# The narrow body of a two-way branch placed first, the wide one behind it

### Which function is being tuned?

```python
x = attn(q, k, v, a_re, a_im)         # (2, 8, 768, 48), a gated recurrence
x = x.transpose(0, 2, 1, 3).reshape(1536, 384)
# mixture of experts: N, D, E, F = 1536, 384, 8, 1024, capacity 384
expert_idx = np.argmax(x @ w_gate, axis=1)
# each expert takes its first `capacity` tokens: disp[e, counts[e]] = x[i]
h = np.maximum(np.einsum('ecd,edf->ecf', disp, w1), 0.0)
y = np.einsum('ecf,efd->ecd', h, w2)
x = gate_w * y[expert_idx, pos]       # zero for tokens beyond capacity
# bilinear stage: w_a, w_b (384, 1536), w_out (1536, 384)
out = (x @ w_a * (x @ w_b)) @ w_out
```

### What does the change do?

The condition of the branch is turned round and its two bodies change places. What each body does, and the marks that other engines wait for, stay as they were.

```diff
             start, seen = pe.n, dict(pe.seen)
-            with nc.tensor.If(n > PART):
-                body(CAP)
+            with nc.tensor.If(n <= PART):
+                body(PART)
             pe.n, pe.seen = start, dict(seen)
             with nc.tensor.Else():
-                body(PART)
+                body(CAP)
             pe.seen = seen
```

### Where does the old version spend its time?

How to read it: one execution, slowest core, us unless ns; L and a number is a source line. 1 busy time by engine, 2 the same in 40 slices (tenths; PEclk the granted TensorE clock), 3 DMA queues, 4 the chain that set the end, 5 groups by cost and what they waited for, 6 DMA issues and landing times.

```text
span 583.6 us, 10187 instructions
## 1 busy us (share of the span) xinstructions
PE 539.6 (92%) x3744; PEld 480.0 (82%) x3745; DVE 369.4 (63%) x898; ACT 291.7 (50%) x679; POOL 51.2 (9%) x63
## 2 busy tenths in 40 slices
PE   0499697789999999999999999999999999999996
PEld 0277365589999988999999998888888888888885
DVE  5998999979889888888888886444322122122121
ACT  5656448656556567787777775343231221312212
POOL 1000000001121232000000000430020000200002
PEclk9967699999999999999999999999999999999999
DMA  8999012599323136567755639720010000100001
GB/s 319 267 390 349 3 61 103 163 236 306 101 66 89 38 109 218 187 219 256 256 201 196 241 122 114 160 81 1 1 54 1 0 1 0 56 1 1 1 0 54
DMA packets 46321, 73.27 MB, mean 126 GB/s; under 512 B 16520, under 2 KB 38792, under 8 KB 45384
## 3 DMA queue, kind: packets, MB, share of 16 engines
q1 hardware_dynamic: 44360, 67.97, 38.1%
q0 software_dynamic: 1920, 4.75, 2.5%
HBM read 55.76 MB, written 16.97 MB: 125 GB/s over the span
## 4 chain that ended last, share of the span: by engine, by line
PE 79%; DVE 9%; DMA 5%; ACT 5%; issue 1%; POOL 0%; SPq 0%; DVEq 0%; ACTq 0%; POOLq 0%
PE psum L1359 26%; PE psum L1332 12%; PE psum L1165 10%; PE psum L1108 10%; PE psum L886 4%; DMA region<-x_rows 3%; PE psum L279 3%; PE psum L701 3%; PE psum L837 3%; PE psum L280 3%; PE psum L888 2%; DVE region L424 2%; DVE queries L424 1%; PE psum L483 1%; DMA raw<-w 1%; DVE region L371 1%
## 5 line engine op out<-in xcount | busy, mean ns | idle before, releaser
L1374 DVE TENSOR_TENSOR ga<-ga,psum 128x512 f32<-128x512 f32 x36 | 24.8, 688 | 129.7 <-PE psum L1359 129.7
L1378 ACT ACTIVATE gh<-ga 128x512 fp32r<-128x512 f32 x36 | 22.8, 632 | 82.0 <-DVE ga L1374 82.0
L1372 ACT ACTIVATE ga<-psum 128x512 f32<-128x512 f32 x36 | 21.5, 598 | 73.5 <-PE psum L1359 73.5
L279 PE MATMUL psum<-region,ident 128*128 128x384 f32 (+1 forms) x42 | 26.6, 729 | 31.9 <-ACT region L289 22.6
L1108 PE MATMUL psum<-xh,w1h 128*128 128x224 f32 x192 | 52.9, 275 | 2.1 <-DVE yl L1210 2.1
L1165 PE MATMUL psum<-hh,w2h 128*128 128x224 f32 x192 | 53.8, 280 | 0.0
L1108 PE MATMUL psum<-xh,w1l 128*128 128x224 f32 x192 | 52.7, 275 | 0.0
L1108 PE MATMUL psum<-xl,w1h 128*128 128x224 f32 x192 | 52.7, 274 | 0.0
L1165 PE MATMUL psum<-hh,w2l 128*128 128x224 f32 x192 | 52.6, 274 | 0.0
L1165 PE MATMUL psum<-hl,w2h 128*128 128x224 f32 x192 | 52.6, 274 | 0.0
L1332 PE MATMUL psum<-woh,gh 128*128 128x384 f32 x144 | 48.3, 335 | 0.4 <-DVE gl L1380 0.4
(11 more groups left out here) (198 smaller groups left out, 1453.3 us busy)
## 6 DMA issues: line engine op xcount, KB each, us to landing
raw<-w SPq DMA_DIRECT2D x14, 1536.0 KB, 6.7
sorted_x<-region SPq DMA_DIRECT2D x8, 579.0 KB, 13.6
queries<-qk SPq DMA_DIRECT2D x4, 1152.0 KB, 26.6
xrow<-sorted_x SPq DMA_DIRECT2D x7, 579.0 KB, 6.8
region<-x_rows SPq DMA_DIRECT2D x14, 288.0 KB, 3.7
queries<-w SPq DMA_DIRECT2D x2, 1536.0 KB, 15.1
x_rows<-region SPq DMA_DIRECT2D x5, 576.0 KB, 3.3
region<-a SPq DMA_DIRECT2D x2, 1152.0 KB, 9.4
```

Of the source, the lines that this page charges most:

```text
L279: nc.tensor.matmul(x, ident[:], x0[:, cut], start=True, stop=False)
L1372: m = act.done(ss.activation(ga[f % 2][:], ba[:, 0:TT], ACT.Copy))
L1374: m = dve.done(tt(ga[f % 2][:], ga[f % 2][:], bb[:, 0:TT], ALU.mult))
L1378: m = act.done(ss.activation(gh[f % GB3][:], ga[f % 2][:], ACT.Copy))
```

### How long did it take before?

| what | value |
|---|---|
| median of three runs | 582.36 us (581.29 to 585.05) |
| profiled execution, its time | 584.83 us |
| profiled execution, its span | 583.6 us |
| TensorE matmuls, busy | 539.6 us, 92% of the span |
| VectorE, busy | 369.4 us, 63% |
| ScalarE, busy | 291.7 us, 50% |
| TensorE's share of the chain that ended last | 79% |
| instruction fetches, queue q8 | 27 packets, 0.44 MB |

### Faster or slower?

The edit hardly moved the run time (-0.42%).

The changed kernel took 581.02 us in the median of 12 runs, the kernel before 582.25 us in 12 runs beside it. The ratio is 0.9958 (95% interval 0.994 to 0.9975): 0.42% or 2.4 us faster, where a loss of about 1 us had been forecast as likeliest. The two medians themselves lie only 1.2 us apart. Disturbed runs, in which the clock was lower, are left out of every ratio but not of the medians; one profile, that of the kernel without a branch, fell in such a run, with a lower clock ahead of the expert stage, so only its expert stage is read.

The account below looks back on a forecast made before the run. TensorE was taken to set the pace in the expert stage. Loop jumps 0 us, new holes up to +4 us and the old hole perhaps -2 us summed to likeliest about +1 us: 583.2 us, between 580.4 and 587 us.

Parts of the forecast that it names:

- a loss of about 1 us: Whole kernel: code met for the first time changes the time by -2 to +4 us, likeliest about +1 us.
- TensorE sets the pace, every expert takes the narrow body, and branches in the loop are hidden: Expert loop: trips of 16.72 to 16.73 us without holes, all matmuls 224 columns wide, jumps behind queued matmuls: 0 us.
- The rival: Loop: end-of-body jumps find nothing queued, 12 passes at 2.06 us, giving 607 us; slower by over 1% had chance 0.08.
- The idle 2.06 us ahead of the first trip's first layer is a fetch behind a jump, not a wait for VectorE: First trip's first layer: split weights were done by 231.64 us, so the 2.06 us hole was read as code fetch.
- The jump now stands at the end of the body before, to code equally far away, so most of the hole should remain: First trip's first layer: most of the 2.06 us hole stays; it may go, 2 us less.
- One or two new holes, up to 4 us, where the first expert's jump and the last one's move: First expert's jump moves behind its layer, last expert's ahead of the final stage: perhaps new holes, at most about 4 us.

### Why was the prediction wrong?

**The main cause.** The kernel before had one branch instruction, the jump over the wide first layer in the first trip of the loop, that took 3192 ns where most others took about 210 ns: its target had not been fetched, and one instruction fetch came in meanwhile. TensorE ran out of queued matmuls and stood idle for 2.06 us. In the changed kernel no branch takes over 323 ns and the hole is gone, which is most of the 2.5 us by which the expert stage got shorter and of the 2.4 us that the ratio gives (0.9958, 0.994 to 0.9975). But the order of the two bodies is not what decides it. With the old order kept and all TensorE code moved by 64 or 128 instructions the kernel gained the same (ratios 0.9953 and 0.9963, longest branch 358 and 373 ns); moved by 256 the stalled branch of 2887 ns and the hole came back (0.9995); and the new order moved by 170 instructions got a stalled branch of 3777 ns and was slower than the kernel before (1.0045, 1.0019 to 1.0071). The change helped by luck: it happened to put a jump's source and target elsewhere among blocks of 256 instructions.

- **TensorE sets the pace, every expert takes the narrow body, and branches in the loop are hidden: right.** A trip took 16.73 us in both kernels, and the same with no branch at all. The sequencer deals with branches while matmuls issued earlier still run, and a taken one takes 0.21 us of its time. The rival, 12 jumps exposed in the loop at 2.06 us each, or 607 us, did not come.
- **The idle 2.06 us ahead of the first trip's first layer is a fetch behind a jump, not a wait for VectorE: right.** The branch of 3192 ns, begun at 231.3 us, shows it, and the hole goes and comes with the place of the code while VectorE's work stays the same.
- **"The jump now stands at the end of the body before, to code equally far away, so most of the hole should remain": wrong.** This is the step that failed. It took the length of the skip as what costs. The skips stayed long; what counts is whether the target has been fetched when the jump is reached, and that hangs on where source and target lie, which moved by a whole body. Of the 16 skips one stalled before and none after. The old hole went whole: 2.06 us, and 2.5 us of the stage with what hung on it. The prediction had its 2 us only as the edge of its sum.
- **One or two new holes, up to 4 us, where the first expert's jump and the last one's move: wrong here.** The trace has 0.17 us at the loop's entry and nothing at the end. The first expert's jump had not fallen in a wait for data before, as the prediction says: it began at 213.6 us, took 370 ns, and matmuls of the stage ahead ran until 215.04 us. In the profiled executions of all seven kernels with a branch, the only branches that stalled stood in the first trip, between its second and its first layer; the jumps of the first expert took at most 373 ns and those behind the loop at most 342 ns. Whether another place in the blocks would make one of them stall was not tried.

The measured median, 581.02 us, lies within the 580.4 to 587 us of the forecast (a sum of up to +4 us gives 586.4, not 587), and within 1% was the likeliest class, but the ratio is clear of 1 on the side that was not expected. That the median falls into the range bears out no step: it does so because the range reached down to the loss of the whole hole.

The page "Runtime: NRT & Kernel Launch" of the Trainium skill, section "Instruction fetch mechanics", says that instructions are refilled in 16 KiB blocks of 256 instructions, and that a taken branch whose target is not in the window forces a DMA fetch first. The runs agree: the stall came back after a move by 256 instructions and not after 64 or 128, and one fetch of 16384 bytes fell in the 3192 ns of the stalled branch. By that rule, the question for this diff was in which block each target lies, and not how long a skip is.

What stays open is by which rule the next fetch is started. All seven kernels with a branch fetched a block 16.7 to 17.1 us after the first expert's first matmul. In four of them a branch waited for it. With the code moved by 64 instructions, the last fetch before the jump at 227.9 us had begun at 221.7 us, and the jump took 333 ns; the next fetch, at 229.1 us, held nothing up. The new order moved by 170 instructions began its stalled branch at 227.7 us and the fetch only at 229.0 us, and no run tells what it waited for until then. The runs show that the position decides. Shifts other than these were not tried.

### What carries over to other kernels?

When an edit only reorders or moves code around branches and the time moves by 2 or 3 us, look first at the longest branch instruction and the instruction fetches inside it, and move the unchanged code by 64 and 128 instructions before the new order is given the credit. A gain of this kind belongs to the layout as a whole and can be lost by the next edit ahead of it. Idle time that the profile puts down to an engine whose work nobody waits for may come from the engine's own sequencer, the part that reads its code: its branches stand in the rows of the line that writes the branch, not among the busy instructions.

### What did the runs show of the hardware?

- A hole of 2 us can cost as much again. After a hole of 2.87 us (the new order moved by 170 instructions), in which TensorE ran no matmul, the granted clock was 0.50 to 0.55 for the next three stretches of 2 us, which is the level of 1.2 instead of 2.4 GHz, and the layer behind took 11.35 instead of 8.04 us; after a hole of 1.76 us (the old order moved by 256 instructions) the layer took 9.92 us, and 9.93 us after the hole of 1.7 us with the change in the second layers alone, where the clock was 0.63 and 0.52 in the two stretches of 2 us behind it. Behind the 2.06 us of the kernel before, in its profiled execution, the clock stayed at 1.00 and the layer took 8.29 us. So the same code in the same place of its blocks cost 2.06 us plus 0.25 us in one execution, and, moved by 256 instructions, 1.76 us plus 1.9 us in the other, each counted against the 8.04 us of a layer further on.
- In the kernel before, a branch in the loop took 208 to 216 ns from the second trip on, mostly 208, where it jumped over the wide body ahead of the narrow one. In the new order the median is 130 ns, half of them short ones of 64 ns and up that fall through into the narrow body, half of them jumps at its end, in the loop 169 to 184 ns but for one of 303 ns in its first trip. The page "Advanced Engine Details and Errata" of the Trainium skill, section "Control Flow Timing", gives about 108 ns for a compare-and-branch; the 208 ns of the jump in the old order are twice that, and the measurement decides.
- A stalled branch took 2430 to 3777 ns, while the fetch in the trace is a single packet of 16384 bytes that took 1.06 to 1.13 us. In all four profiled executions with a stall (the kernel before, the same moved by 256 instructions, the change in the second layers alone, the changed kernel moved by 170 instructions) the branch ended 1.36 to 1.43 us after the packet had landed.
